# One tile's split-precision product as one product of 384 columns, its halves added on VectorE

**Trace summary.** One profiled execution on the slowest core, in us unless ns is written; L12 is line 12 of the kernel. 1 busy time (PEld: TensorE's weight loads), 2 busy tenths in 40 slices (PEclk: granted clock), 3 DMA queues, 4 the chain that ended last, 5 costly groups with the idle time before them and its releaser, 6 DMA issues.

```text
span 971.7 us, 20171 instructions
## 1 busy us (share of the span) xinstructions
PE 962.2 (99%) x7917; PEld 908.4 (93%) x7917; DVE 601.8 (62%) x1364; ACT 385.0 (40%) x1027; POOL 162.0 (17%) x210
## 2 busy tenths in 40 slices
PE   8999999999999999999999999999999999999998
PEld 5889999999999999999999989999999999999998
DVE  7887656566555565555358685634749946667552
ACT  5776554344344444444335433232324422222221
POOL 6304510014000000000007740000008910000000
PEclk9999999999999999999999999999999999999999
DMA  9635521025110210110222301112023132120202
GB/s 233 203 126 109 101 58 45 27 75 104 27 40 26 75 56 26 60 39 6 71 93 87 99 21 41 49 44 66 1 87 117 61 106 88 44 87 23 88 10 78
DMA packets 55661, 67.88 MB, mean 70 GB/s; under 512 B 6760, under 2 KB 37832, under 8 KB 55568
## 3 DMA queue, kind: packets, MB, share of 16 engines
q1 hardware_dynamic: 48112, 62.67, 20.6%
q0 software_dynamic: 6816, 3.55, 2.7%
q10 hardware_dynamic: 640, 0.39, 0.2%
HBM read 52.42 MB, written 14.16 MB: 69 GB/s over the span
## 4 chain that ended last, share of the span: by engine, by line
PE 92%; DVE 3%; ACT 3%; issue 1%; DMA 1%; ACTq 0%; DVEq 0%
PE bank L574 28%; PE bank L575 28%; PE bank L576 28%; PE bank L538 2%; PE bank L502 2%; PE bank L523 2%; PE bank L560 1%; PE bank L514 1%; ACT weights L1103 1%; DMA q_first<-qT 1%; DVE weights L795 1%; ACT prob L1059 1%; PE bank L548 0%; DVE g_sb L820 0%; ACT g_sb L1092 0%
## 5 line engine op out<-in xcount | busy, mean ns | idle before, releaser
L574 PE MATMUL bank<-x_hl,gv_hl 128*128 128x256 f32 x768 | 217.4, 283 | 1.5 <-ACT p_sb L1132 0.9
L576 PE MATMUL bank<-x_hl,gv_hl 128*128 128x256 f32 x768 | 217.3, 283 | 0.0
L575 PE MATMUL bank<-x_hl,gv_hl 128*128 128x256 f32 x768 | 217.3, 283 | 0.0
L574 PEld LDWEIGHTS bank<-x_hl,gv_hl 128*128 128x128 f32 x768 | 147.3, 192 | 2.9 <-ACT p_sb L1132 1.1
L574 PE MATMUL bank<-x_hl,weights 128*128 128x384 f32 (+1 forms) x448 | 147.2, 329 | 2.0 <-DVE weights L795 1.7
L575 PEld LDWEIGHTS bank<-x_hl,gv_hl 128*128 128x128 f32 x768 | 147.3, 192 | 0.9
L574 PE MATMUL bank<-g_hl,weights 128*128 128x384 f32 (+1 forms) x448 | 147.7, 330 | 0.2 <-DVE g_hl L829 0.2
L576 PEld LDWEIGHTS bank<-x_hl,gv_hl 128*128 128x128 f32 x768 | 147.3, 192 | 0.0
L1310 POOL TENSOR_TENSOR gv_hl<-gv_raw,gv_hl 128x256 fp32r<-128x256 f32 x84 | 72.1, 894 | 451.2 <-ACT gv_hl L1109 451.2
L575 PE MATMUL bank<-x_hl,weights 128*128 128x384 f32 (+1 forms) x448 | 143.4, 320 | 0.0
L576 PE MATMUL bank<-g_hl,weights 128*128 128x384 f32 (+1 forms) x448 | 143.3, 320 | 0.0
(11 more groups left out here) (127 smaller groups left out, 1602.0 us busy)
## 6 DMA issues: line engine op xcount, KB each, us to landing
landing<-w SPq DMA_DIRECT2D x32, 256.0 KB, 5.0
x_raw<-yT_scratch SPq DMA_DIRECT2D x14, 512.0 KB, 4.4
v_win<-v_windows SPq DMA_DIRECT2D x46, 105.0 KB
q_sb<-qT SPq DMA_DIRECT2D x88, 48.0 KB, 2.2
partT_scratch<-out_sb SPq DMA_DIRECT2D x16, 256.0 KB, 2.2
out_sb<-partT_scratch SPq DMA_DIRECT2D x4, 1024.0 KB, 5.0
outT<-out_sb SPq DMA_DIRECT2D x16, 256.0 KB, 2.0
k_sb<-kT SPq DMA_DIRECT2D x14, 288.0 KB, 3.7
```

The source lines that it names most:

```text
L574: nc.tensor.matmul(out, w_hi, x_hi, start=first, stop=False)
L575: nc.tensor.matmul(out, w_hi, x_lo, start=False, stop=False)
L576: return nc.tensor.matmul(out, w_lo, x_hi, start=False, stop=last)
```

**Old kernel.**

- median of 3 runs: 972.93 us (972.37 to 973.45)
- profiled execution: its own time: 973.48 us
- its span: 971.7 us
- TensorE busy (matmul / weight load): 962.2 us (99%) / 908.4 us (93%)
- VectorE busy: 601.8 us (62%)
- ScalarE busy: 385.0 us (40%)
- GpSimd busy: 162.0 us (17%)
- granted TensorE clock: 1.0 of full speed

**Reference program.**

```python
q_d, k_d, v_d = (z.reshape(B, H, S // 4, 4, D).mean(axis=3) for z in (q, k, v))
out_d = softmax(q_d @ k_d.T / 8) @ v_d                    # pooled attention
mask = abs(pos[:, None] - pos[None, :]) < 4
out_local = softmax(where(mask, q @ k.T / 8, -1e9)) @ v   # local attention
x = repeat(out_d, 4, axis=2) + out_local                  # (4, 8, 576, 64) -> 2304 x 512
h = x @ w_in                                              # 2304 x 2048
g = where(h > 0, h, exp(minimum(h, 0)) - 1)
y = g @ w_out                                             # 2304 x 512
out = (silu(y @ w_gate) * (y @ w_val)) @ w_out2           # 2304 x 512
```

**Change tried.** In the second tile the high and the low part of x, which lie in two blocks of 192 columns, are given to one product of 384 columns with the high weights; the bank then holds the high sum in columns 0 to 191 and the low one in columns 192 to 383. The low weights still meet the high part of x in 192 columns. ScalarE copies the low half to SBUF, VectorE adds the high half to it, and Relu and the maximum then read this sum from SBUF.

```diff
--- before.py
+++ after.py
@@ -61,6 +61,8 @@
 STEPS = NT1 * NF1
 WIDE1 = 2 * GROUP
 G_RING = 3
+
+SPLIT_TILE = 1
 TILE_OF_GROUP = [next(t for t, (g0, n) in enumerate(TILE_GROUPS) if g0 <= g < g0 + n) for g in range(GROUPS)]
 
 
@@ -276,6 +278,7 @@
         g_at = ra.at
         g_hl = ra("g_hl", [P, G_RING, 2, WIDE1], F32R)
         g_sb = ra("g_sb", [P, 2, WIDE1], F32)
+        h_sb = ra("h_sb", [P, 2, GROUP], F32)
         y_at = ra.at
         y_sb = ra("y_sb", [P, KC, WIDE1], F32)
 
@@ -369,6 +372,7 @@
 
         hid_done, acc_done = sem("hid_done"), sem("acc_done")
         r_done = sem("r_done")
+        half_done, h_done = sem("half_done"), sem("h_done")
         e_done, t_done, g_done = sem("e_done"), sem("t_done"), sem("g_done")
         g_hi_done, g_lo_done = sem("g_hi_done"), sem("g_lo_done")
         acc_free = sem("acc_free")
@@ -575,6 +579,16 @@
             nc.tensor.matmul(out, w_hi, x_lo, start=False, stop=False)
             return nc.tensor.matmul(out, w_lo, x_hi, start=False, stop=last)
 
+        def two_halves(bank, n, w_at, x, first, last):
+
+
+            w_hi, w_lo = w_at
+            if not last:
+                nc.tensor.matmul(bank[:, 0:2 * n], w_hi, x, start=first, stop=False)
+                return nc.tensor.matmul(bank[:, 0:n], w_lo, x[:, 0, :], start=False, stop=False)
+            nc.tensor.matmul(bank[:, 0:n], w_lo, x[:, 0, :], start=False, stop=False)
+            return nc.tensor.matmul(bank[:, 0:2 * n], w_hi, x, start=False, stop=True)
+
         def pe_hidden(pe, s, chunks=range(KC)):
             t, f = s // NF1, s % NF1
             n, (half, cols) = width1(t), x_columns(t)
@@ -587,6 +601,9 @@
                     last = (TILE_GROUPS[t][0] + TILE_GROUPS[t][1] - 1) * PAIRS + c
                     pe.wait_ge(x_hi_done, last + 1)
                     pe.wait_ge(x_lo_done, last + 1)
+                if t == SPLIT_TILE:
+                    mm = two_halves(hid[s % 2], n, stationary(2 * f, c), x_hl[:, half, :, c, cols], c == 0, c == KC - 1)
+                    continue
                 mm = three_passes(hid[s % 2][:, 0:n], stationary(2 * f, c), x_hl[:, half, 0, c, cols],
                                   x_hl[:, half, 1, c, cols], c == 0, c == KC - 1)
             if chunks[-1] == KC - 1:
@@ -814,6 +831,14 @@
         def dve_elu(dve, s):
             n = width1(s // NF1)
             g = g_sb[:, s % 2, 0:n]
+            if s // NF1 == SPLIT_TILE:
+                k = s - SPLIT_TILE * NF1
+                h = h_sb[:, s % 2, 0:n]
+                dve.wait_ge(half_done, k + 1)
+                nc.vector.tensor_tensor(h, hid[s % 2][:, 0:n], h, ALU.add).then_inc(h_done, 1)
+                dve.wait_ge(e_done, s + 1)
+                nc.vector.scalar_tensor_tensor(g, g, -1.0, h, ALU.add, ALU.max).then_inc(g_done, 1)
+                return
             dve.wait_ge(e_done, s + 1)
             if s < 2 * NF1:
 
@@ -1087,7 +1112,14 @@
             act.wait_ge(hid_done, s + 1)
             wait(act, g_lo_done, s - 1)
             if s < 2 * NF1:
-                nc.scalar.activation(g_sb[:, s % 2, 0:n], hid[s % 2][:, 0:n], ACT.Relu, scale=-1.0).then_inc(r_done, 1)
+                h = hid[s % 2][:, 0:n]
+                if s // NF1 == SPLIT_TILE:
+                    k = s - SPLIT_TILE * NF1
+                    h = h_sb[:, s % 2, 0:n]
+                    wait(act, g_done, s - 1)
+                    nc.scalar.activation(h, hid[s % 2][:, n:2 * n], ACT.Copy).then_inc(half_done, 1)
+                    act.wait_ge(h_done, k + 1)
+                nc.scalar.activation(g_sb[:, s % 2, 0:n], h, ACT.Relu, scale=-1.0).then_inc(r_done, 1)
                 act.wait_ge(r_done, s + 1)
                 nc.scalar.activation(g_sb[:, s % 2, 0:n], g_sb[:, s % 2, 0:n], ACT.Exp, scale=-1.0).then_inc(e_done, 1)
                 return
```

**After the run.** The edit cost 0.8% of the run time.

The changed kernel takes 981.19 us (median, 980.77 to 981.75) against 973.16 us for the kernel before (972.93 without its fourth execution, as the forecast had it): 8.0 us slower, ratio 1.008 with a 95% interval of [1.0063, 1.0096]. The forecast was 975.6 us with a range of 970.5 to 978.5, so the direction was right and the size was not.

The account below looks back on a forecast made before the run. TensorE, busy 99% of the span, was taken to bound the kernel. The slower chain's lag, near 6 us less 2.4, ends TensorE's tile some 3 us later; with a little less for overlap, 972.9 + 2.7 = 975.6 us, range 970.5 to 978.5.

Parts of the forecast that it names:

- way to the other side: Second tile: added operations overlap existing VectorE and ScalarE waits, lag stays under 2.4 us, whole 3.0 us arrive: 969.9 us; faster 0.22.
- The product's gain: Second tile's hidden products on TensorE: one wide replaces two narrow, about 0.047 us for each of 64 chunks, 3.0 us.
- The length of the chain: ScalarE and VectorE in the second tile: 0.74 us more a step, one step's uncovered; pair from 7.31 to about 8.05 us.
- The shield: Second tile: probabilities' copy ends 2.4 us before the output products that need it, so TensorE is delayed that much less.
- lag of about 6 us: Second tile: copy of transposed probabilities comes 0.74 us later in the first pair, 0.75 more each next, near 6 us.
- an overlap that it didn't name: Final sum: a little less for overlap missed, turning some 3 us later into 972.9 + 2.7 us.

**Why the prediction was right in direction and wrong in size.**

**The main cause.** The second tile stopped being paced by TensorE. The copy on ScalarE and the addition on VectorE stand in series ahead of Relu and Exp, and a pair of steps on the chain through these two engines went from 6.23 us of work with a pause of 1.08 us to 8.16 us with no pause. TensorE, which then wanted 6.95 us a pair, waited 8.7 us in the tile. The tile, from the attention's output products next to 82 us to the first copy of its own result, took 73.30 us in place of 66.50, so 6.8 of the 8.0 us arise in it. Three runs isolate this. The wide product without the sum (so without the low part of x in the result) took 971.2 us where the kernel before took 974.2. The sum without the wide product had the tile at 73.1 us, as long as with both. And the wide product with as many copies, and one addition fewer, whose results nothing on the chain needs took 970.0 against 974.2. It isn't the work that costs, it is its place in the series. The prediction's way to the other side, that the added work falls into waits that both engines have anyway, came true only there.

**The product's gain, forecast at 3.0 us, right.** With the sum taken out, pairs took 6.95 us (6.93 forecast), and the medians were 971.18 and 974.23 us, 3.05 apart. The Trainium skill, "TensorE: Matmul & The Clock Gate", section "LDWEIGHTS (loading the stationary operand)", gives a load of 128 columns as 128 / 1.2, which is 107 ns. By that rule, an estimate, a product of 192 columns would be held by its weight load and not by its columns. This case's spacing agrees, such products start 0.11 us apart, but no run separates the load from the columns.

**The length of the chain, forecast at 8.05 us a pair, nearly right.** Measured 8.16. The forecast's own rows give 8.11: besides the odd step's 0.74 us they put Relu of the even step at 111.74 us instead of 111.68, and these 0.06 it left out. The 0.74 us of a copy and an addition with their handovers came out exactly in odd steps. In even steps the addition queues on VectorE behind the normalising and the low part, as forecast, and costs 1.19 us. That order matters was shown two ways: with the change in even steps only a pair took 7.36 us, in odd steps only 7.13, with equal numbers of operations; and with the low part moved behind the addition the pair fell from 8.16 to 7.89 us, and the loss from 8.0 to 5.1 us (from 6.8 to 4.8 at equal mean clocks, as told below). The Trainium skill, same page, section "Architectural detail: the array is 16× 32×32, not 1× 128×128", has ScalarE and VectorE as strict first in, first out; this case's trace agrees: with the change in even steps only, the copy was done at 112.18 us and the addition that waited for nothing else started at 112.87, right behind its predecessors.

**The shield, forecast at 2.4 us, the step that failed.** The prediction let TensorE be shielded by the 2.4 us between the end of the copy of the transposed probabilities and the output products that need it, as measured at 109.20 and 111.58 us. That distance is not a stock that the tile brings along. In the kernel before it stands at 0.35 us where the change begins, and grows inside the tile, because TensorE is slower there than the chain: the next three copies start 6.2, 7.0 and 6.7 us apart, the products 7.3. ScalarE's timeline of the kernel before gives the copy at the entry, and that of the middle:

```profile
81.53 0.47 ACT L1067 ACTIVATE probT<-bank 118x384 f32<-118x384 f32 x1
...
101.43 0.47 ACT L1067 ACTIVATE probT<-bank 118x384 f32<-118x384 f32 x1
```

and TensorE's, the output products that use them:

```profile
82.35 0.57 PE L538 MATMUL bank<-probT,v_win 118*64 118x64 f32 x12
...
104.27 0.57 PE L538 MATMUL bank<-probT,v_win 118*64 118x64 f32 x12
```

82.35 - 82.00 = 0.35 us at the entry, 104.27 - 101.90 = 2.37 us three pairs on. With the change the chain is the slower one from its first pair, so the distance never grows: TensorE already waits 0.38 us at 90.33. No run varied the distance at the entry; all eight kernels have 0.25 to 0.36 us of it. The forecast's own lag of about 6 us (0.74 us for each of eight pairs), less 0.35 instead of 2.4, would have given 972.9 + 5.65, some 978.6 us. With the measured 0.85 us a pair for eight pairs it is 6.8 us less 0.35, near 979.4.

That 8 times 0.85 is just the 6.8 us by which the tile grew is partly luck. Between the output products the change added 0.1 and 1.3 us in the first two pairs, 0.85 in each of four steady ones, and 2.0 in what follows, nearly all of it the wait of 1.99 us for the normalised probabilities at 145.79 us.

**A slip in the sum.** Near 6 us less 2.4 is 3.6, which the forecast put down as "some 3", and it then took 0.3 more off for an overlap that it didn't name: 0.9 us without a reason. Of the 5.6 us by which it missed, about 2 belong to the shield, 0.9 to this, 0.8 to the pair's 0.85 us instead of 0.74, and 1.4 lie outside the tile; some 0.4 remain.

**The rest, 1.4 us of the difference between the two profiled spans (971.7 and 979.9 us), isn't the tile.** 0.6 us lie ahead of it (it begins at 82.94 instead of 82.35 us) and 0.8 behind. The part ahead is TensorE's clock. The changed kernel came to its first hidden product 0.47 us earlier (24.93 and 25.40 us), but ran at half clock from about 25.5 to 28.8 us and needed 58.0 us from that product to the tile. The six kernels whose profile shows clock 1.00 there needed 56.8 to 57.0, whatever was changed in the tile.

All four executions of the changed kernel have a mean clock of 0.998. Of 35 later executions of the kernel before, 18 have 1.000 and a median of 973.17 us, and seven have 0.998 and a median of 974.37. At an equal mean clock the change thus costs 981.19 - 974.37 = 6.8 us, which is what the tile shows. The sum without the wide product had clock 1.000 in all its executions: 979.56 - 973.17 = 6.4 us, with a tile 6.6 us longer. With the low part behind the addition, five executions at 1.000 have a median of 977.96 us, 4.8 above. The fall of the clock lies ahead of the change, in a program that is the same in both kernels, and the kernel before has such falls too, so it isn't shown to belong to the change; why all four executions of the changed kernel had one stays open, and for those without a profile the mean doesn't say where it was. The 0.8 us behind the tile (823.7 and 822.9 us) are less than the other kernels differ among themselves there, 822.8 to 824.6 us with the same program.

**What to carry to other kernels.**

Work that leaves the busiest engine for two half-idle ones is cheap only if it isn't in series with what that engine will need, or if pauses of that series can hold it (changed in the odd steps alone, the pair fell from 7.31 to 7.13 us). Write down the cycle of the repeating unit on the other engines with its pauses taken out, add the new latencies and what stands in line ahead of them, and compare it with the busiest engine's own cycle. If it comes out longer, count the excess in every repetition, and grant as a buffer only the distance found where the change begins, not the one that the old balance builds up later. The position in an engine's program decides as much as the duration: the same copy and addition cost nothing, 0.74 or 1.19 us. And when differences are as small as here, compare executions with the same mean granted clock: a fall to half clock for a few microseconds moved the kernel before by 1.2 us.

**What the runs showed of the hardware that was not expected.**

TensorE's clock fell to half for some microseconds in several executions of a kernel on one core with a nearly full TensorE. From the changed kernel's stretches (us, TensorE busy and instructions, granted clock, DMA share, GB/s):

```profile
21.00:26.00 5.00, 4.78 (x115) 0.94 0.94 327
26.00:27.00 1.00, 1.00 (x7) 0.50 1.03 275
27.00:28.00 1.00, 1.00 (x6) 0.50 1.02 312
28.00:29.00 1.00, 1.00 (x8) 0.58 0.83 303
29.00:30.00 1.00, 1.00 (x21) 1.00 0.23 88
```

0.50 is 1.2 of 2.4 GHz. The products of 192 columns then start 0.21 us apart instead of 0.11. The changed kernel came to its first hidden product 0.47 us earlier than the kernel before (24.93 and 25.40 us), and reached the second tile 0.59 us later. Its mean clock was 0.998 in all four executions; in the kernel before, in the profiled one, it was 1.0, but 17 of its 35 later executions have 0.995 to 0.998, with times of 973.73 to 977.01 us against 972.41 to 973.91 at 1.000. TensorE had hardly been idle when the clock fell at about 25.5 us: it was busy 4.78 of the 5.00 us up to 26. With the sum taken out it was busy without a gap from 22 to 26 us, and the clock still fell to half at about 24.3 us and stayed there until about 31. The kernel with the low part behind the addition shows a second place, behind waits:

```profile
140.00:142.00 2.00, 1.24 (x12) 1.00 0.29 79
142.00:144.00 2.00, 1.17 (x5) 0.74 0.00 0
144.00:146.00 2.00, 2.00 (x8) 0.50 0.00 0
146.00:148.00 2.00, 2.00 (x39) 0.91 0.00 0
```

Products of 384 columns took 0.32 us there instead of 0.176, about 1.3 us in nine of them, which hid in that execution most of what the shorter pairs had saved. Just ahead of this fall TensorE had waited 1.58 us. In the changed kernel, at the same point of the program, it waited 1.99 us and the clock stayed at 1.00. What decides it was not tried.
